# Experts with the 32x32 turns on VectorE and weight loads by quarter rows, and VectorE's first attention scores ahead of the second pair's key maxima

## What was changed

The x of a tile is gathered as 128 quarter rows (32 tokens, four quarters of 128 columns), one tile per gather, four tiles ahead, by a second table of indices. VectorE turns x and the relu output in 32x32 blocks, in place of TensorE's transposes and ScalarE's copies. The turn leaves feature 128q + 32c + i on partition 32q + i, so an expert's weight chunk is now loaded into 32 partitions, four rows of 4 KB on each. The first product is made in two halves in two banks, the second product follows in the same tile, and each expert is one loop. The splits of the dense layer's weights move: half of them to ScalarE, and most of them later. In attention, VectorE's key maxima of the second pair and the first sum of v come after the first scores.

```diff
-EARLY = 5
-SPLIT = {5: 5, 7: 6, 8: 7}
+WIN_SLOT = 3
+WIN_LOW = {2: 5, 3: 6, 5: 7}
+WOUT_HIGH = {2: 2, 4: 3, 6: 4, 8: 5, 10: 6, 11: 7}
+WOUT_LOW = {4: 2, 6: 3, 8: 4, 10: 5, 11: 6, 13: 7}
...
-        xg = at("x_sorted", b, [P, NBLK, DM])
+        xg = at("x_sorted", b, [P, CG, P])
+        x_now = at("x_one_tile", b + 2 * KB, [P, P])
         c = b + 37 * KB + 512
-        xblk = at("x_one_block", c, [P, DM])
-        xTt = at("xT_tile", c + 2 * KB, [P, KC, MT])
-        hid = at("hidden", c + 2 * KB + 512, [P, FG])
-        hT = at("hidden_T", c + 3 * KB + 512, [P, JC, P])
+        xTt = at("xT_tile", c, [P, KC, MT])
+        hid = [at(f"hidden{u}", c + (1 + u) * KB // 2, [P, P]) for u in range(2)]
+        hT = [at(f"hidden_T{u}", c + (3 + u) * KB // 2, [P, KC, MT]) for u in range(2)]
...
-                sp.dma_start(wslot[s][:, c, :], weights[NCH * src + c, :, :]).then_inc(w_loaded[s][c % FLIGHT], 16)
+                rows, dst = weights[NCH * src + c, :, :], wslot[s][:, c, :]
+                if src < E:
+                    half, q = KC * (c // KC), MT * (c % KC)
+                    rows, dst = rows.rearrange("(b i) f -> i b f", i=MT), wslot[s][q:q + MT, half:half + KC, :]
+                sp.dma_start(dst, rows).then_inc(w_loaded[s][c % FLIGHT], 16)
...
-            pool.wait_ge(idx_ready, 1)
-            for k in range(NBLK + 3):
-                if k < NBLK:
-                    pool.indirect_dma_start(xg[:, k, :], None, xd,
-                                            bass.IndirectOffsetOnAxis(ap=idx[:, k:k + 1].bitcast(U32), axis=0))\
-                        .then_inc(gathered[k % 4], 16)
-                if k >= 3:
-                    pool.wait_ge(gathered[(k - 3) % 4], 16 * ((k - 3) // 4 + 1))
-                    pool.sem_inc(blocks_ready, 1)
+            pool.wait_ge(gidx_ready, 1)
+            xq = xd.rearrange("t (q f) -> (t q) f", q=CG)
+            for j in range(CG):
+                pool.indirect_dma_start(xg[:, j, :], None, xq,
+                                        bass.IndirectOffsetOnAxis(ap=gidx[:, 0, j:j + 1].bitcast(U32), axis=0))\
+                    .then_inc(gathered[j], 16)
+            for j in range(2):
+                pool.wait_ge(gathered[j], 16)
+                pool.sem_inc(x_ready, 1)
...
-            def scatter_block(k):
+            def block_of_tiles(k):
 
                 for j in range(CG):
+                    pool.wait_ge(xt_ready, CG * k + (j + 1))
+                    g.tensor_copy(gidx_now[:, j:j + 1], gidx[:, bass.ds(k + 1, 1), j:j + 1].rearrange("p o q -> p (o q)"))\
+                        .then_inc(gidx_copied, 1)
+                    pool.wait_ge(gidx_copied, CG * k + (j + 1))
+                    pool.sem_inc(gidx_taken, 1)
+                    pool.indirect_dma_start(xg[:, j, :], None, xq,
+                                            bass.IndirectOffsetOnAxis(ap=gidx_now[:, j:j + 1].bitcast(U32), axis=0))\
+                        .then_inc(gathered[j], 16)
+                    pool.wait_ge(gathered[(j + 2) % CG], 16 * (k + (1 if j < 2 else 2)))
+                    pool.sem_inc(x_ready, 1)
...
-            def copy_xT(n):
-
-                primed(act, t1_ready, n + 1)
-                primed(act, h_ready, n)
-                src = xb_ps[:, :].rearrange("p (c q r) -> p c q r", c=KC, q=CG)
-                sc.activation(xTt[:, :, :], src[:, :, bass.ds(n % CG, 1), :].rearrange("p c q r -> p c (q r)"), ACT.Copy)\
-                    .then_inc(xt_ready, 1)
-
-            def copy_block(n):
-
-                act.wait_ge(blocks_ready, n // CG + 1)
-                primed(act, t1_ready, n)
-                sc.activation(xblk[:, :], xg[:, bass.ds(n // CG, 1), :].rearrange("p o f -> p (o f)"), ACT.Copy)\
-                    .then_inc(block_copied, 1)
-
-            def relu(n):
-
-                primed(act, h_ready, n + 1)
-                primed(act, t2_ready, n)
-                sc.activation(hid[:, :], h_ps[:, 0:FG], ACT.Relu).then_inc(relu_done, 1)
+            def relu(n, u):
+
+                act.wait_ge(h_ready[u], n + 1)
+                sc.activation(hid[u][:, :], h_ps[u][:, 0:P], ACT.Relu).then_inc(relu_done[u], 1)
...
-            def copy_hT(n):
-
-                primed(act, t2_ready, n + 1)
-                primed(act, y_ready, n)
-                sc.activation(hT[:, :, :], ht_ps[:, 0:JC * P].rearrange("p (j q) -> p j q", j=JC), ACT.Copy)\
-                    .then_inc(ht_ready, 1)
...
+            def win_high(c):
+
+                chunk_wait(act, WIN_SLOT, 1, c)
+                sc.activation(win_hi[:, c, :], wslot[WIN_SLOT][:, c, :], ACT.Copy).then_inc(win_hi_act, 1)
+
+            def wout_high(c):
+
+                chunk_wait(act, 0, 2, c)
+                sc.activation(wout_hi[:, c, :], wslot[0][:, c, :], ACT.Copy).then_inc(wout_hi_done, 1)
+
+            act.wait_ge(expert_done, 7)
+            for c in range(KC, NCH):
+                win_high(c)
...
-            make_summary(1)
-            sum_tokens(0)
             for s in range(STEPS):
                 neg_scores(s, s % GPP, s % 2)
                 if s == 0:
+                    sum_tokens(0)
                     copy_vs(0, 1)
+                if s == 1:
+                    make_summary(1)
...
+            dve.wait_ge(gidx_spread, 1)
+            v.tensor_scalar(gidx[:, 0:NBLK, :], gidx_ps[:, 0:CG * NBLK].rearrange("p (q k) -> p k q", q=CG), float(CG),
+                            group_col[:, :], ALU.mult, ALU.add).then_inc(gidx_ready, 1)
...
-            def win_high(c):
-
-                chunk_wait(dve, 3, 1, c)
-                v.tensor_copy(win_hi[:, c, :], wslot[3][:, c, :]).then_inc(win_hi_done, 1)
-
-            def win_low(c):
-
-                dve.wait_ge(win_hi_done, c + 1)
-                v.tensor_tensor(win_lo[:, c, :], wslot[3][:, c, :], win_hi[:, c, :].bitcast(F32), ALU.subtract)\
+            def take_x(n):
+
+                dve.wait_ge(x_ready, n + 1)
+                v.tensor_copy(x_now[:, :], xg[:, bass.ds(n % CG, 1), :].rearrange("p o f -> p (o f)")).then_inc(x_taken, 1)
+
+            def turn_x(n):
+
+                dve.wait_ge(x_taken, n)
+                v.transpose(xTt[:, :, :].rearrange("p c q -> p (c q)"), x_now[:, :]).then_inc(xt_ready, 1)
+
+            def turn_hidden(n, u):
+
+                dve.wait_ge(relu_done[u], n + 1)
+                v.transpose(hT[u][:, :, :].rearrange("p c q -> p (c q)"), hid[u][:, :]).then_inc(ht_ready[u], 1)
+
+            dve.wait_ge(base_ready, 1)
+            last_tile = dve.value_load(base[0:1, E:E + 1], min_val=E, max_val=MAXT) - 1
+            dve.wait_ge(x_ready, 1)
+            v.transpose(xTt[:, :, :].rearrange("p c q -> p (c q)"), xg[:, 0, :]).then_inc(xt_ready, 1)
+            with dve.Fori(0, last_tile) as n:
+                turn_hidden(n, 0)
+                take_x(n + 1)
+                turn_hidden(n, 1)
+                turn_x(n + 1)
+            turn_hidden(last_tile, 0)
+            turn_hidden(last_tile, 1)
+            dve.sem_inc(xt_ready, CG - 1)
+
+            def win_low(c, sem, count):
+
+                dve.wait_ge(sem, count)
+                v.tensor_tensor(win_lo[:, c, :], wslot[WIN_SLOT][:, c, :], win_hi[:, c, :].bitcast(F32), ALU.subtract)\
                     .then_inc(win_lo_done, 1)
 
-            dve.wait_ge(expert_done, 5)
-            win_high(0)
-            for c in range(NCH):
-                if c + 1 < NCH:
-                    win_high(c + 1)
-                win_low(c)
-
-            def wout_split(c):
-
-                chunk_wait(dve, 0, 2, c)
-                v.tensor_copy(wout_hi[:, c, :], wslot[0][:, c, :]).then_inc(wout_hi_done, 1)
+            def wout_low(c):
+
                 dve.wait_ge(wout_hi_done, c + 1)
                 v.tensor_tensor(wout_lo[:, c, :], wslot[0][:, c, :], wout_hi[:, c, :].bitcast(F32), ALU.subtract)\
                     .then_inc(wout_lo_done, 1)
 
             dve.wait_ge(expert_done, 7)
-            for c in range(EARLY):
-                wout_split(c)
+            for c in range(KC):
+                chunk_wait(dve, WIN_SLOT, 1, c)
+                v.tensor_copy(win_hi[:, c, :], wslot[WIN_SLOT][:, c, :]).then_inc(win_hi_done, 1)
+                win_low(c, win_hi_done, c + 1)
...
+                    if g == 0 and f in WIN_LOW:
+                        win_low(WIN_LOW[f], win_hi_act, WIN_LOW[f] - KC + 1)
+                    if g == 0 and f in WOUT_LOW:
+                        wout_low(WOUT_LOW[f])
...
-            def transpose_block(n):
-
-
-                if isinstance(n, int) and n == 0:
-                    pe.wait_ge(blocks_ready, 1)
-                    x = xg[:, 0, :]
-                else:
-                    primed(pe, block_copied, n)
-                    x = xblk[:, :]
-                for c in range(KC):
-                    last = te.transpose(xb_ps[:, P * c:P * (c + 1)], x[:, P * c:P * (c + 1)], ident[:, :])
-                last.then_inc(t1_ready, 1)
-
-            def first_product(n, e):
-
```

(116 more changed lines are left out.)

## The computation

```python
# 1. attention, batch 2, 8 heads, 768 tokens, head size 64: window of 16 beside 24 block summaries
k_sum = k blocks of 32 .max();  v_sum = v blocks of 32 .mean()
a = softmax([window scores, scale * q @ k_sum.T + log(32)])
x = a @ [v, v_sum]                          # 1536 tokens x 512
# 2. experts, 8, one per token, only where x @ w_skip > 0
e = argmax(x @ w_gate);  y = relu(x @ w1[e]) @ w2[e]      # w1 512x1024, w2 1024x512
x = x + gate * y
# 3. dense layer
h = x @ w_in;  out = (h * cos(h)) @ w_out                 # 512x2048, 2048x512
```

## Baseline

| what | value |
|---|---|
| median of 3 runs | 521.6 us |
| the profiled execution: its time, its span | 521.56 us, 519.8 us |
| TensorE / VectorE / ScalarE / GpSimd busy | 458.9 / 289.8 / 211.7 / 79.5 us |
| expert stage, first to last TensorE product | 116.5 to 225.3 us |
| VectorE in 112 to 190 us | 0.00 us busy |
| TensorE idle for "issue" in the stage, lines 1196, 1183 | 6.4 + 5.9 us |
| last scatter issued, first y read back and used | 232.3 us, 237.5 us |
| first product of the dense layer | 245.6 us |

### Profiler output for the unedited kernel

How to read it: one execution, slowest core, us unless ns; L and a number is a source line. 1 busy time by engine, 2 the same in 40 slices (tenths; PEclk the granted TensorE clock), 3 DMA queues, 4 the chain that set the end, 5 groups by cost and what they waited for, 6 DMA issues and landing times.

```text
span 519.8 us, 10988 instructions
## 1 busy us (share of the span) xinstructions
PE 458.9 (88%) x4241; PEld 363.7 (70%) x4241; DVE 289.8 (56%) x706; ACT 211.7 (41%) x450; POOL 79.5 (15%) x161
## 2 busy tenths in 40 slices
PE   0788999358899969695999999999999999999996
PEld 0566777354567646494778888888888888888884
DVE  2798685500000005564488877576677677665664
ACT  0467657102333423202354444444544544444443
POOL 5455321035142213140000000000000000000000
PEclk9999789568999988987999999999999999999999
DMA  9979879999999689817000000033000002000002
GB/s 220 229 234 242 276 212 361 386 396 365 313 378 404 251 279 380 301 63 243 3 0 0 2 0 2 0 122 121 1 0 2 1 1 81 1 0 0 1 0 82
DMA packets 36143, 77.36 MB, mean 149 GB/s; under 512 B 4416, under 2 KB 15680, under 8 KB 36096
## 3 DMA queue, kind: packets, MB, share of 16 engines
q1 hardware_dynamic: 32800, 69.89, 40.4%
q0 software_dynamic: 1760, 4.98, 3.0%
q10 hardware_dynamic: 1536, 1.84, 1.1%
HBM read 65.95 MB, written 10.75 MB: 148 GB/s over the span
## 4 chain that ended last, share of the span: by engine, by line
PE 49%; DVE 2%; issue 1%; DMA 1%; ACT 1%; POOL 1%; POOLq 0%; ACTq 0%; DVEq 0%
PE bank L1137 16%; PE bank L1138 16%; PE bank L1139 16%; PE bank L1237 1%; DMA y_stage<-y_tokens 1%; DVE reduced L969 1%; DVE reduced L972 1%; POOL y_tokens L547 1%; DMA y_tokens<-y_out,row_of_slot_now 0%; ACT h_copy L691 0%; ACT turns L688 0%; DVE reduced L975 0%; DVE x_tile L946 0%; DVE gT_lo L984 0%; POOL row_of_slot_now L540 0%
## 5 line engine op out<-in xcount | busy, mean ns | idle before, releaser
L1137 PE MATMUL bank<-x2T,win_hi 128*128 128x512 f32 x192 | 76.4, 398 | 1.4 <-DVE x2T L952 1.4
L1137 PE MATMUL bank<-wout_hi,gT_hi 128*128 128x512 f32 x192 | 75.0, 391 | 2.9 <-DVE gT_lo L984 2.9
L1138 PE MATMUL bank<-x2T,win_hi 128*128 128x512 f32 x192 | 75.5, 393 | 0.0
L1139 PE MATMUL bank<-x2T,win_lo 128*128 128x512 f32 x192 | 75.4, 393 | 0.0
L1139 PE MATMUL bank<-wout_hi,gT_lo 128*128 128x512 f32 x192 | 74.8, 389 | 0.0
L1138 PE MATMUL bank<-wout_lo,gT_hi 128*128 128x512 f32 x192 | 74.8, 389 | 0.0
L695 ACT ACTIVATE turns<-reduced,half_pi 128x512 f32<-128x512 f32 x48 | 34.8, 724 | 73.9 <-DVE reduced L975 73.9
L688 ACT ACTIVATE turns<-bank,quarter 128x512 f32<-128x512 f32 x48 | 33.0, 688 | 71.1 <-PE bank L1139 71.1
L914 DVE CAST win_hi<-w_slot 128x1024 fp32r<-128x1024 f32 x8 | 5.5, 692 | 94.7 <-PE bank L1202 94.2
L965 DVE TENSOR_SCALAR turns<-turns 128x512 f32<-128x512 f32 x48 | 20.5, 426 | 60.4 <-ACT turns L688 60.4
L567 ACT ACTIVATE prob<-neg_scores,neg_max 128x120 f32<-128x120 f32 x96 | 30.0, 384 | 38.3 <-DVE neg_max L761 38.3
(11 more groups left out here) (152 smaller groups left out, 683.9 us busy)
## 6 DMA issues: line engine op xcount, KB each, us to landing
w_slot<-weights SPq DMA_DIRECT2D x80, 512.0 KB, 7.1
k_padded<-k_T SPq DMA_DIRECT2D x8, 384.0 KB, 6.1
v_tok<-v_pairs SPq DMA_DIRECT2D x8, 384.0 KB, 8.4
v_window<-v_pairs SPq DMA_DIRECT2D x8, 384.0 KB, 4.6
y_tokens<-zeros SPq DMA_DIRECT2D x6, 512.0 KB, 7.7
x_tile<-x_plain SPq DMA_DIRECT2D x12, 256.0 KB, 4.5
out<-out_stage SPq DMA_DIRECT2D x12, 256.0 KB, 2.1
q<-q_T SPq DMA_DIRECT2D x7, 384.0 KB, 7.3
```

Source lines behind the costliest of these rows:

```text
L1137: te.matmul(out_ap, a[0], b[0], start=start, stop=False)
L1138: te.matmul(out_ap, a[0], b[1], start=False, stop=False)
L1139: return te.matmul(out_ap, a[1], b[0], start=False, stop=stop)
```

## A guess before measuring

The prediction took TensorE to bound the expert stage while weights are there, with GpSimd close behind. From 521.6 us it took 7 (tiles), 3 (code) and 2 (start), added 3 (end): 513 us, range 505 to 539.

## On the chip

Slower: a run takes 7.0% more time than it did.

The changed kernel takes 556.9 us (553.8 to 560.7, 4 runs) where the one before takes 521.4 us (516.8 to 522.7) on the same chip: ratio 1.070, 95% interval 1.061 to 1.080. The profiled execution spans 554.1 us, against 519.8.

A forecast was written before the change was run, and what follows sets the result against it.

The forecast's parts named there:

- the sum: Whole kernel: 521.6 - 7 - 3 - 2 + 3 = 512.6 us, called 513; faster was given 0.58.
- 7 us off for shorter tiles: Expert stage: 4.3 us a tile, 0.4 us less than before, over 18 tiles.
- 3 for less code: Expert stage: one loop per expert gives back 3 of the 12 us TensorE's products wait on nothing but issue.
- 2 for an earlier start: Kernel start: VectorE's first scores come earlier, but loads fill the DMA queues for 40 us, so only 2 us.
- 3 back at the end: Kernel end: GpSimd's gathers and scatters of empty last tiles and the later weight splits cost 3 us.
- The slow load: Expert weights: loads into 32 partitions at about half rate come 20 to 25 us late, about 541 us; slower 0.36.
- TensorE's tile: Expert stage: without transposes, TensorE's tile goes from 4.71 to about 4.0 us; 4.3 taken because GpSimd comes close.
- 4.1 forecast: Expert stage, GpSimd: a scatter at 2.03 us and a gather at the same price, 4.1 us a tile for both.
- VectorE's first scores: Kernel start: they stand at 14.02 us behind the second pair's key maxima and can start at 8.

## Afterwards

### Why the prediction was wrong

**The main cause: while expert weights are loaded into 32 partitions at a time, the DMA engines move 231 GB/s instead of 368 to 389.** With nothing but those loads put back over all 128 partitions, the changed kernel takes 496.3 us, not 556.9: they cost it 60.6 us, and the rest of the change saves 24 (496.3 against 520.2 before, ratio 0.953, interval 0.945 to 0.960). Put alone into the kernel before, they cost 49 us (569.1 against 520.2). With the source rows laid side by side nothing changed (557.9 us), nor with 64 partitions for each load, 0 to 63 or 64 to 127 (555.0 us, 231 GB/s). With half of the loads on partitions 32 to 95 the rate jumped to between 300 and 401 GB/s in bursts, 6,193 packets of 4 KB took 180 ns or less, where it was 3,624 with 64 partitions on one side, and the kernel took 545.1 us. Loading the quarters in the order 0, 2, 1, 3 gave about the same time, 544.9 us, but only 3,873 such packets. So what counts is where a load lands, and the middle 64 partitions do what the lower 64 cannot. The median packet of 4 KB takes 159 ns with loads over all partitions and 288 ns in the changed kernel, 1.8 times as long, with the 16 DMA engines busy in both. The Trainium skill, "SBUF — State Buffer", section on the DMA port swizzle, states that partitions 0 to 63 reach no more ports than 0 to 31, eight of 16, and 64 to 127 the other eight. With that the runs agree: 64 partitions on one side are no faster than 32. The Trainium skill gives, in the same section, 189 GB/s for partitions 0 to 31 at 1 MiB and about 218 as the limit. The 231 GB/s hold gathers and scatters too; the expert loads by themselves, 40 of 512 KB in 101.8 us, come to 206 GB/s, between the two, and over all partitions to 356 (40 in 59.0 us).

**The step that failed** was the silent one: the sum (7 us off for shorter tiles, 3 for less code, 2 for an earlier start, 3 back at the end, so 513 from 521.6) took the loads as they were and counted only what the engines do. The loads cost 60.6 us, which the sum put at nothing. The slow load stood in the prediction as the strongest way to slower, at 541 us and with the Trainium skill's rule beside it, but slower was given 0.36 against 0.58 for faster, and the range ended at 539, below it. The profile before left little room for a slow load: the DMA engines were already at a share of 1.01 with 368 GB/s from 112 to 170 us, so little of a loss of rate there could be hidden. It should have led.

**The slow load's price was too small**: 541 us, for weights 20 to 25 us late, against 557. The kernel with slow loads and the one with fast loads show where the cost lies; their profiled spans differ by 58.7 us (554.1 and 495.4). The first product of the experts comes 14.0 us later (131.2 against 117.2), since SyncE issues the last store of x later, behind the slow loads, and the store takes longer to land; the prediction had no such term. The expert stage is 42.8 us longer (121.7 against 78.9): TensorE waits 24.8 us for weights, its two products are busy 84.8 us in place of 72.3, as its granted clock is 0.57 to 0.81 in the stretches with long waits (1.00 from 116 to 200 us with fast loads), and its waits for nothing but issue are 4.7 us longer. From the experts' end to the dense layer it is 1.8 us more. Against the kernel before, the dense layer starts 34.6 us later: 27.6 in the experts' end (252.9 against 225.3), and 7 behind it (27.3 against 20.3 us), of which 5 come with fast loads too.

**TensorE's tile was right in kind, too small in size.** The prediction said that a tile could take about 4.0 us without TensorE's transposes, took 4.3 for GpSimd's sake, and 7 us off for the stage. With fast loads a tile takes 3.79 us while GpSimd keeps up, against 4.71 before, 0.9 us less: up to 17 us over 18 tiles. The 4.0 was added up from busy times, which overlap in the profile: those of a tile before add up to 4.98 us (1.93, 0.66, 1.95 and 0.44) where the tile takes 4.71. From the first product to the experts' end the stage takes 79 us (117.2 to 196.1) in place of 109 (116.5 to 225.3), so 30 us. Of the other 13 us or more, the waits of the two products on nothing but issue give 6 (from 12.3 to 6.5 us), where 3 us were counted. The rest was not traced, and which part of the change took it away was not tried. Without the slow loads the sum's 513 us would have missed on the other side, by 17 us (496.3).

**GpSimd** was costed right: 4.07 us for a gather and a scatter, against 4.1 forecast. With fast loads it holds TensorE, as forecast, but late and not at 4.3: it may lag some tiles, so TensorE first runs at 3.79 us a tile, and from about 150 us on three tiles take 4.04 us each, GpSimd's own pace, with ScalarE's copy of y waiting up to 0.6 us for GpSimd. TensorE's second product waited for that copy only 0.7 us in the stage.

**The start gave nothing**, where 2 us were counted: with fast loads the first product of the experts stands at 117.2 us, before at 116.5. VectorE's first scores do stand at 8.05 us in place of 14.02, as forecast, but the lead is lost on the way. Where was not traced; the DMA engines are full in the first 20 us (shares of 1.01 before, 1.02 with fast loads).

**The end gave back more**: from the experts' end to the dense layer 25.4 us (196.1 to 221.5) in place of 20.3, so 5 us where 3 were counted. GpSimd issues the last scatter, of an empty tile, 12.3 us after the experts' end (208.4), where before it was 7.0 (232.3 against 225.3).

### What to carry to other kernels

When a change moves a transpose to another engine, look at what it does to the layout of the loads: loads into 32 partitions, or into 64 on one side (0 to 63 or 64 to 127), ran at six tenths of the rate of loads over all 128 here, and what was issued behind them came later too. Where the DMA engines are already full, price the load before the compute. Here the same layout in SBUF came at full rate with the rows put in order ahead of the launch, one row to each of 128 partitions, and then the rest of the change paid 24 us.

### What the runs showed that was not expected

- The DMA share says nothing of the loss: 1.03 at 231 GB/s, 1.01 at 389. Only the GB/s, or the time of a packet, shows it.
- The order of loads matters a little: 0, 2, 1, 3 moves 258 GB/s in 140 to 170 us, where 0, 1, 2, 3 moves 231, and the median packet takes 256 ns instead of 288. In the time of the kernel the gain is not clear of the noise (ratios to before 1.059 and 1.070, with intervals that overlap).
- Neither fewer packets nor rows side by side helps: 2,048 packets of 16 KB gave 234 GB/s and 557.9 us, as 8,192 of 4 KB gave 231 and 556.9.
- VectorE's turn of 128 x 128 in 32x32 blocks takes 312 ns, and hides wholly behind a half product of about 1 us: a tile takes 3.79 us, all of it TensorE's two products, as long as GpSimd does not hold it back.
